# Attention's loads of q, k and v in another order, and a semaphore for each group's v

**Profiler page.** The page is one execution under the profiler, slowest core; times in us unless marked ns, Lnnn a source line. Parts: engine busy times, 40 slices in busy tenths (PEclk is TensorE's granted clock), DMA queues, the critical chain, the costliest instruction groups (busy, mean ns, idle before and its releaser), DMA issues. The chain is left out here.

```text
span 2046.0 us, 29802 instructions
## 1 busy us (share of the span) xinstructions
PE 2019.0 (99%) x10611; PEld 1829.4 (89%) x10611; DVE 1433.8 (70%) x2462; ACT 901.9 (44%) x1659; POOL 1162.7 (57%) x1519
## 2 busy tenths in 40 slices
PE   7999999999999999999999999999999999999999
PEld 6888999999999999999999998999999999998998
DVE  5775877766667676666666778776666666778876
ACT  5763333333333333333333577443333333377775
POOL 3455656455556575555555567666545555657663
PEclk9998999999999999999999999999999999999999
DMA  7631122222112222211222222322212221222221
GB/s 140 128 64 62 62 62 83 62 71 75 62 62 81 64 62 62 83 62 62 73 72 63 64 71 64 102 62 76 70 62 73 72 62 65 80 63 63 93 72 53
DMA packets 159299, 147.69 MB, mean 72 GB/s; under 512 B 64432, under 2 KB 126128, under 8 KB 159152
## 3 DMA queue, kind: packets, MB, share of 16 engines
q1 hardware_dynamic: 159152, 145.79, 24.5%
HBM read 141.05 MB, written 4.72 MB: 71 GB/s over the span
## 5 line engine op out<-in xcount | busy, mean ns | idle before, releaser
L508 POOL TENSOR_TENSOR w_lo<-w_raw,w_hi 128x256 fp32r<-128x256 f32 x480 | 354.2, 767 | 747.0 <-ACT w_hi L857 747.0
L1126 DVE SCALAR_TENSOR_TENSOR acc<-psum,prob_eps,acc 128x512 f32<-128x512 f32 x516 | 387.1, 751 | 273.8 <-PE psum L732 273.1
L732 PE MATMUL psum<-w_hi,h_lo 128*128 128x512 f32 x1440 | 563.8, 392 | 0.0
L730 PE MATMUL psum<-w_hi,h_hi 128*128 128x512 f32 x1440 | 562.1, 390 | 0.6 <-issue 0.6
L731 PE MATMUL psum<-w_lo,h_hi 128*128 128x512 f32 x1440 | 561.1, 390 | 0.0
L671 PE MATMUL psum<-x_hi_a,w_hi 128*128 128x384 f32 x1296 | 438.1, 338 | 4.5 <-DVE c L1093 3.7
L674 PE MATMUL psum<-x_hi_a,w_lo 128*128 128x384 f32 x1296 | 438.7, 338 | 0.0
L673 PE MATMUL psum<-x_lo_a,w_hi 128*128 128x384 f32 x1296 | 437.0, 337 | 0.0
L501 POOL TENSOR_TENSOR w_lo<-s_tmp,w_hi 128x256 fp32r<-128x256 f32 x480 | 356.1, 773 | 0.0
L732 PEld LDWEIGHTS psum<-w_hi,h_lo 128*128 128x128 f32 x1440 | 270.5, 188 | 56.2
L730 PEld LDWEIGHTS psum<-w_hi,h_hi 128*128 128x128 f32 x1440 | 270.3, 188 | 42.8 <-issue 0.9
(11 more groups left out here) (118 smaller groups left out, 2752.2 us busy)
## 6 DMA issues: line engine op xcount, KB each, us to landing
w_raw<-in_moe_w_dram SPq DMA_DIRECT2D x192, 512.0 KB, 3.6
w_raw<-in_moe_w_in_dram SPq DMA_DIRECT2D x24, 512.0 KB, 3.4
w_raw<-in_moe_w_out_dram SPq DMA_DIRECT2D x24, 512.0 KB, 3.7
v_l<-in_v_dram SPq DMA_DIRECT2D x24, 128.0 KB, 3.5
out_dram<-acc SPq DMA_DIRECT2D x2, 1536.0 KB, 6.7
raw_l_q<-in_q_dram SPq DMA_DIRECT2D x8, 288.0 KB, 4.9
raw_l_k<-in_k_dram SPq DMA_DIRECT2D x8, 288.0 KB, 5.6
raw_s_q<-in_q_dram SPq DMA_DIRECT2D x16, 144.0 KB
```

The costliest lines, as they stand in the source:

```text
L508: pool.tensor_tensor(w2_lo[n % 2][piece], w2_raw[piece], w2_hi[n % 2][piece].bitcast(f32), ALU.subtract).then_inc(w2_lo_s, 1)
L730: pe.matmul(dst, h_hi[:, i, kk, js], w2_hi[s][:, i, :], start=(i == 0), stop=False)
L732: mm = pe.matmul(dst, h_lo[:, i, kk, js], w2_hi[s][:, i, :], start=False, stop=(i == 1))
L1126: ins = dve.scalar_tensor_tensor(a, y, 1.0 if bare else gate_of(n, j), a, ALU.mult, ALU.add)
```

**Starting point.**

| what | value |
|---|---|
| time, median of 3 runs | 2040.68 us (2036.92 to 2040.81) |
| profiled execution: its time, its span | 2047.78 us, 2046.0 us |
| TensorE matmul (PE) busy | 2019.0 us, 99% of the span |
| VectorE (DVE) busy | 1433.8 us, 70% |
| GpSimd (POOL) busy | 1162.7 us, 57% |
| ScalarE (ACT) busy | 901.9 us, 44% |
| loads and stores | 147.69 MB, 72 GB/s in the mean |

**Reference program.**

```python
scores = scale * np.matmul(q, k.transpose(0, 1, 3, 2))          # B, H, S, D = 4, 8, 576, 64
mask_local = (rel >= 0) & (rel < 32)                            # heads 0 to 3
mask_strided = (rel >= 0) & (pos[None, :] % 32 == pos[:, None] % 32)   # heads 4 to 7
masks = np.stack([mask_local if h < H // 2 else mask_strided for h in range(H)], axis=0)
scores = np.where(masks[None, :, :, :], scores, -1000000000.0)
scores = scores - np.max(scores, axis=-1, keepdims=True)
attn = np.exp(scores)
attn = attn / (np.sum(attn, axis=-1, keepdims=True) + 1e-09)
return np.matmul(attn, v).astype(np.float32)
```

**Modification.** The semaphore that counted all local v loads, and the one that counted all strided ones, become eleven, one for each group. The context product of a group waits for that group's own loads. The order of issue changes: strided q and k have their own waits, and go between the groups of strided v of the batch before; a batch's local v is issued after the strided v of the batch before it. Sizes, buffers and the number of transfers stay as they are.

```diff
--- before.py
+++ after.py
@@ -201,7 +201,8 @@
                     x_blk(p, 0, 1), x_blk(p, 1, 1)][o]
 
         qk_in = [[sem(f"{n}_in_{kind}") for n in "qk"] for kind in "ls"]
-        v_in = [sem(f"v_in_{n}") for n in "ls"]
+
+        v_in = [sem(f"v_in_{g}") for g in range(GROUPS)]
         gate_in = sem("gate_in")
         ident_in = sem("ident_in")
         masks_in = sem("masks_in")
@@ -365,52 +366,61 @@
                     src = w2.rearrange("e (c p) d -> p e c d", p=P)[:, e, 2 * m:2 * m + 2, :]
                 sp.dma_start(w2_raw[:, :, :], src).then_inc(w2_in, 16)
 
-            def load_qk(b, kind):
-                wait(sp, filled, (b - 1) * (2 * FILLS) + FILLS * (kind + 1) if b else 0)
-                raw, run = ((raw_l, L_RUN), (raw_s, S_RUN))[kind]
+            def load_qk_local(b):
+                wait(sp, filled, (b - 1) * (2 * FILLS) + FILLS if b else 0)
                 for n, src in enumerate((q, k)):
-                    if kind == 0:
-
-                        tokens = src.rearrange("b h (f p j) d -> f p j b h d", f=2, j=run // 2)
-                        for f in range(2):
-                            sp.dma_start(raw[n][:, f * (run // 2):(f + 1) * (run // 2), :]
-                                         .rearrange("p j (h d) -> p j h d", h=NH),
-                                         tokens[f, :, :, b, 0:NH, :]).then_inc(qk_in[kind][n], 16)
-                    else:
-                        tokens = src.rearrange("b h (p j) d -> p j b h d", j=run)
-                        for h in range(NH):
-                            sp.dma_start(raw[n][:, :, h * D:(h + 1) * D],
-                                         tokens[:, :, b, NH + h, :]).then_inc(qk_in[kind][n], 16)
+
+                    tokens = src.rearrange("b h (f p j) d -> f p j b h d", f=2, j=L_RUN // 2)
+                    for f in range(2):
+                        sp.dma_start(raw_l[n][:, f * (L_RUN // 2):(f + 1) * (L_RUN // 2), :]
+                                     .rearrange("p j (h d) -> p j h d", h=NH),
+                                     tokens[f, :, :, b, 0:NH, :]).then_inc(qk_in[0][n], 16)
+
+            def load_qk_strided(b, n):
+                wait(sp, filled, (b - 1) * (2 * FILLS) + FILLS + FILLS // 2 * (n + 1) if b else 0)
+                tokens = (q, k)[n].rearrange("b h (p j) d -> p j b h d", j=S_RUN)
+                for h in range(NH):
+                    sp.dma_start(raw_s[n][:, :, h * D:(h + 1) * D],
+                                 tokens[:, :, b, NH + h, :]).then_inc(qk_in[1][n], 16)
 
             def load_v_local(b):
                 view = v.rearrange("b h s d -> s b h d")
                 for t in range(L_TILES):
                     wait(sp, ctxed, (b - 1) * GROUPS + t + 1 if b else 0)
                     s0 = max(0, t * L_ROWS - STRIDE)
-                    sp.dma_start(v_l[:, t, :, 0:D], view[s0:s0 + P, b, 0:NH, :]).then_inc(v_in[0], 16)
-
-            def load_v_strided(b):
+                    sp.dma_start(v_l[:, t, :, 0:D], view[s0:s0 + P, b, 0:NH, :]).then_inc(v_in[t], 16)
+
+            def load_v_strided(b, t):
                 view = v.rearrange("b h (m r) d -> r m b h d", r=STRIDE)
-                for t in range(S_TILES):
-                    wait(sp, ctxed, (b - 1) * GROUPS + L_TILES + t + 1 if b else 0)
-                    n_res = rows_of(L_TILES + t) // PER_RES
-                    for h in range(NH):
-                        sp.dma_start(v_s[0:n_res * PER_RES, t, h, 0:D],
-                                     view[t * RES_TILE:t * RES_TILE + n_res, :, b, NH + h, :])\
-                            .then_inc(v_in[1], 16)
+                wait(sp, ctxed, (b - 1) * GROUPS + L_TILES + t + 1 if b else 0)
+                n_res = rows_of(L_TILES + t) // PER_RES
+                for h in range(NH):
+                    sp.dma_start(v_s[0:n_res * PER_RES, t, h, 0:D],
+                                 view[t * RES_TILE:t * RES_TILE + n_res, :, b, NH + h, :])\
+                        .then_inc(v_in[L_TILES + t], 16)
 
             sp.dma_start(ident[:, :], eye.ap()).then_inc(ident_in, 16)
-            load_qk(0, 0)
+            load_qk_local(0)
             sp.dma_start(masks[:, :, :], hidden.ap()).then_inc(masks_in, 16)
+            load_qk_strided(0, 0)
+            load_qk_strided(0, 1)
+            load_v_local(0)
             for b in range(B):
 
-                load_qk(b, 1)
-                load_v_local(b)
+
                 if b + 1 < B:
-                    load_qk(b + 1, 0)
-                load_v_strided(b)
+                    load_qk_local(b + 1)
+                load_v_strided(b, 0)
+                load_v_strided(b, 1)
                 if b == 0:
                     sp.dma_start(gate_raw[:, :, :], w_gate.rearrange("(c p) e -> p c e", p=P)).then_inc(gate_in, 16)
+                for n in range(2):
+                    load_v_strided(b, 2 + n)
+                    if b + 1 < B:
+                        load_qk_strided(b + 1, n)
+                load_v_strided(b, 4)
+                if b + 1 < B:
+                    load_v_local(b + 1)
                 if b == 1:
                     load_w1(0)
                     load_w2(0)
@@ -619,9 +629,7 @@
             def context(b, g):
                 n = b * GROUPS + g
                 kind = int(g >= L_TILES)
-                per_b = 16 * (L_TILES if kind == 0 else S_TILES * NH)
-                if g == 0 or g == L_TILES:
-                    pe.wait_ge(v_in[kind], b * per_b + per_b)
+                pe.wait_ge(v_in[g], 16 * (1, NH)[kind] * (b + 1))
                 pe.wait_ge(prob_out, n + 1)
                 wait(pe, ctx_out, n)
                 r, w = rows_of(g), keys_of(g)
```

**Predicted.** The tensor engine was taken to bound attention, the first 155 us or so; 2.46 + 1.12 + 0.73 + 2 x 1.7 = 7.7 us at most, cut to a 5.7 us gain, gave 2035.0 us, range 2031.0 to 2039.5.

**After the run.** New time over old: 0.9979, so close to no change.

The changed kernel took 2037.29 us in the median (2032.75 to 2041.13, 22 executions) against 2040.31 us for the kernel before (2036.92 to 2046.19, 22 executions). The ratio is 0.9979, with a 95% interval of 0.9971 to 0.9987: 0.21%, or 4.3 us of 2040. (The two medians are 3.0 us apart, a quotient of 0.9985, inside that interval.) The profiled execution took 2037.91 us, with a span of 2036.1 us.

What follows compares the result with a forecast made beforehand.

Steps and rivals of the forecast that it cites:

- TensorE's path sets the end in attention: First 155 us or so: the tensor engine is nearly always busy, so time taken off its path reaches the kernel's end.
- Three waits for loads go: Attention: TensorE's waits for strided v in batches 0 and 2 (2.46, 1.12 us) and for strided q (0.73 us) come back.
- Each wait costs another 1.7 us by the clock: Behind each of the two strided v waits: granted clock 0.72 over 6.00 us, about 1.7 us more lost each time.
- The other engines' chain takes part of it back: Attention: without the waits, the chain through ScalarE and VectorE sometimes holds back the next product; 5.7 of 7.7 us taken.
- small new waits: Batch 0: last strided v group issued around 46 us, needed around 49 us, local v following closely; waits can appear, unsized.
- The slower end by waits for the next batch's q, k and local v: Late in each batch: late loads each cost a wait and clock dip of some 3 us, ending near 2046 us; slower 0.05.

**Why the prediction was right, and where its sum was off.**

It gave 2035.0 us (2031.0 to 2039.5), a gain of 5.7 us, or 0.28%; measured were 2037.29 us and 0.21%, 4.3 us, with an interval of 2.7 to 5.9 us. The forecast gave a chance of 0.62 to a gain of over 0.2%; an interval of 0.13 to 0.29% doesn't decide that.

**TensorE's path sets the end in attention: right.** The forecast was that a wait taken off this engine reaches the end of the kernel. In one profile of each kernel the same context product late in attention starts 6.8 us earlier (143.81 to 137.00 us), of which 3.45 us are time lost to the low clock. In the mean of two profiles of the kernel before and three of the changed one, with the loss by low clock taken off, that product starts 3.4 us earlier and the whole span is 3.0 us shorter. Behind 200 us neither kernel runs matmuls at a low clock.

**Three waits for loads go: right, and this is the main cause.** They were 2.46, 0.73 and 1.12 us in one profile of the kernel before and 2.60, 0.20 and 0.56 us in another; the changed kernel has 0 to 0.8 us in three profiles, so 3.5 us less in the mean. Over 91 and 46 executions the mean gain is 4.9 us, and 3.0 us of it (2.7 to 3.4 when the executions are drawn again at random) are time at an equal clock. That this part is the waits is borne out by waits of 4.0 us in all put back into the changed kernel: it took 2.9 us more in the mean, 2.2 us of them at an equal clock.

**Each wait costs another 1.7 us by the clock: the price was right, the number of dips was not.** The forecast read 0.72 over 6 us behind both waits for v as their fixed price, 3.4 us. One dip does cost 1.7 us: the losses of all 13 profiles are 1.7 us or a multiple of it. But in a second profile of the same kernel the clock stayed at 1.00 behind the longest wait and fell behind the one of 0.56 us; with waits of 2.99 and 0.98 us put back into the changed kernel it fell behind the first alone. By the mean clocks of the timed executions (0.99667 and 0.99759) the change wins 1.9 us here (1.1 to 2.6), not 3.4. This is the term of the sum that was mis-sized most. The Trainium skill, page "TensorE: Matmul & The Clock Gate", section "What's actually happening", says that the clock follows how busy the engine has been lately, at one of two levels, and that its timing is not tied to the kernel's start. The trace agrees on the levels (stretches at 0.50 and 1.00). Dips that come and go behind the same wait fit the rest, which no run here tests.

**The other engines' chain takes part of it back: hardly seen, and the cut came out by luck.** The forecast cut the sum from 7.7 to 5.7 us for this reason. The runs leave at most about 0.5 us for it: 3.5 us of waits went and 3.0 us arrived at an equal clock. The rest of the way from 7.7 to the mean gain of 4.9 us is 1.5 us that the clock gave less (1.9 instead of 3.4) and 0.8 us by which the waits of the one profile at hand (4.3 us) exceed the 3.5 us that went in the mean. A cut was needed, but mostly for these other reasons.

**The order, and small new waits: half seen.** The forecast named the first strided context product's wait for twenty loads as the fault and the order as a risk. The runs show that both parts of the change are needed. With the semaphores alone the ratio to the kernel before is 1.0000 (0.9986 to 1.0013): the wait moves to the next batch's strided q, 2.78 us, since it is issued behind all twenty v loads. With the order alone it is 1.0035 (1.0023 to 1.0047), 7 us slower: an 8.49 us wait for the last v group, which the order now issues later. The small new waits that were forecast for batch 0 came in batch 2, with 0.2 and 0.8 us in two of three profiles (up to 1.1 us in variants with the same order). The slower end by waits for the next batch's q, k and local v, at 2046 us, did not come: in the three profiles of the changed kernel TensorE waited for none of them after the start.

**The profile overstated the gain.** The two profiled executions are 9.9 us apart, 3.45 us of it because the one of the kernel before lost 10.25 us to low clock at the handover from attention to the first network, and the one of the changed kernel 6.80 us. The kernels with the semaphores alone and with the order alone lost 1.7 us there, and no relation to what had changed could be read; one dip stands there in all 13 profiles, with and without the change, in or just behind 40 matmuls of 8 columns. The forecast put nothing on this part. How the 1.9 us of the clock divide between attention and the handover the timed executions don't show.

**What to carry to other kernels.**

When one queue issues nearly without a pause, a wait for too many loads and a load issued too late hide each other: freeing one alone moves the wait to the other. Lay the issue times and the need times of every load side by side, and change order and semaphores together. A dip of the clock behind an idle stretch is a chance and not a fixed charge, so read how often it comes from several profiles, or from the mean granted clock of many executions, before adding it to a sum.

**What the runs showed of the hardware.**

Four transfers of strided q merged into one took 0.85 instead of 3.36 us to issue, but the issues of local v behind them grew from 3.30 to 7.97 us, and the same loads of q, k and v together took 11.4 to 12.8 us of the queue in each batch, instead of 10.5 to 11.3 us: fewer issues did not make the queue faster.

The low level of the granted clock came behind idle stretches of 0.56 to 8.5 us, and did not come behind one of 2.60 us. Of the waits for loads after the start, over 13 profiles, five of six above 2 us had a dip behind them and two of eight between 0.5 and 1.2 us. What was lost behind a wait was 1.7 us or a multiple of it each time (3.4 us behind a wait of 2.78 us, 5.1 us behind one of 3.30 us). A busy engine does not exclude the low level: in each of the 13 profiles it came once in a stretch of 40 matmuls with 8 columns, or just behind its end.

All of the loss lay ahead of 200 us, in every profile; from there to the last matmul the clock was full. Its total, from 3.5 to 13.7 us in one execution, is as large as the effect that was to be measured. The times follow it: executions of the kernel before with a mean clock of 0.994 took 2045.9 us in the mean, and those with 0.999 took 2038.3 us. That is most of why the same kernel's times spread over 8 to 11 us and a ratio needs its interval.
